# Attention, gated MLP and soft mixture on one core: rounding the weights a tick sooner, sums, turn and products with v of eight attention phases a tick later

## The chip, the cores and the metric

The kernel runs on one core of one Trainium2 chip. Its engines work side by side, each on its own queue of instructions: TensorE (PE, matmuls; PEld is its weight load), VectorE (DVE), ScalarE (ACT), GpSimd (POOL) and SyncE (SP), which only issues DMAs. They wait for each other by semaphores. The metric is the device time of one execution in microseconds, as the median of several runs.

## The reference

Three stages in a row, all in float32:

```python
scores = scale * np.matmul(q, k.transpose(0, 1, 3, 2))       # q, k, v: (4, 8, 576, 64)
scores = np.where(block_i >= block_j, scores, -1e9)          # blocks of 64 positions
attn = np.exp(scores - scores.max(-1, keepdims=True))
attn = attn / (attn.sum(-1, keepdims=True) + 1e-09)
x = (attn @ v).transpose(0, 2, 1, 3).reshape(2304, 512)

h = x @ w_in                                                 # (512, 2048)
g = np.where(h >= 1, h, np.where(h <= -1, 0.0, (h + 1) ** 2 / 4))
x = g @ w_out                                                # (2048, 512)

logits = x @ phi                                             # 32 slots, 8 experts of 4
d = softmax(logits, axis=0); slot_input = d.T @ x
slot_out[e] = np.maximum(slot_input[e] @ w1[e], 0) @ w2[e]   # w1: (512, 1024), w2: (1024, 512)
out = softmax(logits, axis=1) @ slot_out
```

## The kernel before

The kernel is written as five programs, one for each engine, all of which walk through the same numbered **ticks** (`TICKS`, 203 of them) and do in each tick what tables say. The tables are the order: no scheduler moves anything. Where two engines meet, a semaphore makes the later one wait, so a tick has no fixed time and engines may be ticks apart.

**Attention** is cut into 48 phases (`PHASE`). A phase is some blocks of 64 query positions of one pair of heads, or of two pairs ("paired": phases 0 to 7, six blocks of up to 192 keys; phases 8 to 23 have three blocks of up to 384). For phase a:
- `scores(a)`, TensorE, tick `SC[a]`: q by k into banks 0 and 1. It waits until both halves of the exponentials of the phase before have read these banks.
- `maxima(a)`, VectorE, the same tick: the maxima of the rows, exchanged between groups of 32 partitions (`own`, `other`, `shift`).
- `exps(a, 0)` and `exps(a, 1)`, ScalarE, one and two ticks later: a half (one head of a pair) each, with the sums of the rows (`rsum`).
- `sums(a)`, VectorE (`rest`, `inv`), and `normalise(a)`, GpSimd, which multiplies the exponentials (`prob`) by `inv`: tick in `sums_at`.
- `turn(a)`, VectorE: transposes `prob` into `prob_t`, tick in `turn_at`. It waits for all of `normalise(a)`.
- `times_v(a)`, TensorE, tick `PV[a]`, banks 2 and 3; then in the same tick `copy_x(a)` on ScalarE (the rounded part `x_hi`) and `split_x(a)` on VectorE (the rest `x_lo`).

Phases 0 to 3 come ahead of the MLP. Phases 4 to 11 have a phase every 4 ticks (`SC` = 6, 10, ... 34), phase 12 is at tick 38, and from there a phase comes every 3 or 4 ticks.

**The MLP** begins at tick `M0` = 7. The 2304 tokens are six units of 384, the 2048 hidden columns 16 blocks of 128, so it has 96 steps i of two ticks each. In tick 7 + 2i TensorE does `first(i)` (12 matmuls into bank 7; it waits until `gate(i-1)` of ScalarE has read that bank), ScalarE `gate(i)` (`g_a`) and VectorE `gate(i)` (`g_full`, two instructions). In tick 8 + 2i ScalarE does `split_g(i)` (`g_hi`), VectorE `split_g(i)` (`g_lo`), and TensorE `second(i-2)` (9 matmuls). Float32 products are made of rounded parts, hi by hi, lo by hi and hi by lo.

**The weights** come raw. During unit 0 ScalarE rounds block f (`split_w`: `w_hi` from `w_raw`, tick in `split_w_at`) and VectorE makes the rest (`split_w_lo`: `w_lo`, the same table; for blocks 0 to 3 GpSimd does it). Eight blocks (`HOME`) stay in SBUF. The eight others (`STREAM` = 4, 6, 8, 10, 12, 13, 14, 15) share a ring of four slots: blocks 12 to 15 are loaded by `load_raw` once `second(4)`, `second(6)`, `second(8)`, `second(10)` have read the slot's old block (ticks 20, 24, 28, 32). `keep_split` writes the parts of the ring's blocks to DRAM (`w_scr`), from where the later units load them.

**Side work** of a finished unit u (turn of y, `part`, `sum`, `turn_d`, `slots`) is laid into ticks of the next unit by a loop that skips every tick which is in `PV` or follows one. It uses the banks 2 and 3 in turn, as the products with v do. `side_turn_d` on TensorE (L763) is followed by two copies on VectorE (L1178 `d_tok`, L1179 `l_tok`).

Within a tick the order is that of the `if` lines in each program: on VectorE gate or split_g, maxima, sums, turn, split_x, split_w_lo, side work; on ScalarE gate or split_g, exps, copy_x, split_w, side work; on TensorE first or second, scores, times_v, side work.

Of the kernel before, what the change touches and what calls it, by code (L numbers as in the profile page):

```python
# [27 lines left out]
def build(nc, qk, v, qk_a, v_a, w_mlp, phi, w1, w2, out):  # L28
    pairs, _, _, S = qk.shape
    D = v.shape[-1]  # L30
    FF = w_mlp.shape[0]
# [19 lines left out]
    with ExitStack() as ctx:  # L51
# [51 lines left out]
        STREAM = [f for f in range(FF) if f not in HOME]  # L103
# [89 lines left out]
        PHASES = len(PHASE)  # L193
# [25 lines left out]
        PRO_PHASES = 4  # L219
        M0 = PRO_PHASES + 3  # L220
# [5 lines left out]
        SC = []  # L226
# [2 lines left out]
            SC.append(a if k < 0 else M0 - 1 + (4 * k if k < 8 else 32 + (k - 8) * 119 // 35))  # L229
        early = lambda a: a < PRO_PHASES  # L230
        scores_at = {SC[a]: a for a in range(PHASES)}
        sums_at = {SC[a] + (1 if early(a) else 3): a for a in range(PHASES)}
        turn_at = {SC[a] + (2 if early(a) else 6 if a < 12 else 5): a for a in range(PHASES)}
        PV = [SC[a] + (3 if early(a) else 8 if a < 12 else 7) for a in range(PHASES)]
        pv_at = {PV[a]: a for a in range(PHASES)}
        exps_at = {}
        for a in range(PHASES):
            for hd in range(2):
                exps_at.setdefault(SC[a] if early(a) else SC[a] + 1 + hd, []).append((a, hd))
        split_w_at = {M0 + 2 * f - 5 if f else M0 - 4: f for f in range(FF)}  # L240
        side_base = lambda u: M0 + 2 * FF * (u + 1)
        turn_y_at, part_at, sum_at, turn_d_at, slots_at = {}, {}, {}, {}, {}
        for u in range(UNITS - 1):
            t = M0 + 2 * FF * (u + 1) + 4
            for table, key, distance in [(turn_y_at, (u, 0), 1), (turn_y_at, (u, 1), 1), (turn_y_at, (u, 2), 1),
                                         (part_at, u, 2), (sum_at, u, 2), (turn_d_at, u, 4), (slots_at, u, 2)]:
                t += distance
                while t in PV or t - 1 in PV:
                    t += 1
# [20 lines left out]
        for t in range(TICKS):  # L270
# [6 lines left out]
            if t in scores_at:  # L277
                a = scores_at[t]
# [92 lines left out]
        X_NEED = [X_DONE(LAST_PHASE[u]) for u in range(UNITS)]  # L371
        assert all(PV[LAST_PHASE[u]] < first_tick(FF * u) for u in range(UNITS))
        W_SPLIT = lambda f: 4 * (f + 1)
        POOL_SPLITS = 4
        pool_split_at = {PRO_PHASES + f: f for f in range(POOL_SPLITS)}
        H_DONE = lambda i: i + 1
        X_FREE = lambda u: H_DONE(FF * (u - N_X + 1) - 1)
        assert all(PV[a] > first_tick(FF * (u - N_X + 1) - 1) for a in range(PHASES) for u in units_of(a) if u >= N_X)
        T_DONE = lambda i: 2 * i + 1
# [61 lines left out]
        def sp_program():  # L441
# [102 lines left out]
            for u in range(UNITS):  # L544
                for n, f in enumerate(STREAM):
                    if n >= N_RING:
                        loads_at[second_tick(FF * u + STREAM[n - N_RING])] = (u, f)
                    elif u:
                        loads_at[second_tick(FF * (u - 1) + STREAM[n - N_RING])] = (u, f)
            keep_at = {t + 4: f for t, f in split_w_at.items() if f in STREAM}  # L550
            expert_at = {}
            for n in range(2, 6):
                expert_at[second_tick(last * FF + HOME[2 * (n - 2) + 1])] = [n]
            t = first_tick(FF * last) + 2
# [5 lines left out]
            qk_at = {SC[LAST_OF[w - N_QK]] + 1: w for w in range(4, len(VISITS))}  # L560
            v_at = {PV[LAST_OF[v_before(w)]] + (1 if w > 5 else 4): w for w in range(4, len(VISITS))}

# [12 lines left out]
            for t in range(TICKS):  # L575
                if t in loads_at:
                    u, f = loads_at[t]
# [447 lines left out]
        def dve_program():  # L1025
# [99 lines left out]
            def split_w_lo(f):  # L1125
                s = slot_of(f)
                dve.wait_ge(s_whi, f + 1)
                if f == POOL_SPLITS:
                    dve.wait_ge(s_wlo, W_SPLIT(f - 1))
                for half in range(2):  # L1130
                    dve.tensor_tensor(lo_slot[s][:, half, :], raw_slot[s][:, half, :],  # L1131
                                      hi_slot[s][:, half, :].bitcast(F32), ALU.subtract).then_inc(s_wlo, 2)
# [70 lines left out]
            for t in range(TICKS):  # L1203
                i, odd = divmod(t - M0, 2)
                if t - 1 in sum_at:
                    side_total(sum_at[t - 1])
                if 0 <= i < MLP_STEPS and not odd:
                    gate(i)
                if 0 <= i < MLP_STEPS and odd:
                    split_g(i)  # L1210
                if t in scores_at and t != M0 - 1:
                    maxima(scores_at[t])
                if t in turn_at and PRO_PHASES - 1 <= t < M0:
                    turn(turn_at[t])
                if t in sums_at:
                    sums(sums_at[t])
                    if early(sums_at[t]):
                        normalise(sums_at[t])
                if t in turn_at and not PRO_PHASES - 1 <= t < M0:
                    turn(turn_at[t])  # L1220
                if t == PRO_PHASES + 1:
                    split_x(0)
                    split_x(1)
                if t in pv_at and t >= PRO_PHASES + 1:
                    split_x(pv_at[t])
                if t == M0 - 1:
                    maxima(scores_at[t])
                if t in split_w_at and split_w_at[t] >= POOL_SPLITS:
                    split_w_lo(split_w_at[t])
                if t in evacuate_at:  # L1230
                    evacuate_y(evacuate_at[t])
                if t in part_at:
                    side_partial(part_at[t])
                if t in sum_at:
                    side_maximum(sum_at[t])
                if t in turn_d_at:
                    side_turn_d(turn_d_at[t])
                if t in slots_at:
                    side_slots(slots_at[t])
# [63 lines left out]
        def pool_program():  # L1303
# [38 lines left out]
            for t in range(TICKS):  # L1342
# [4 lines left out]
                if t == M0 + 27:  # L1347
                    selections()

        sp_program()  # L1350
        pool_program()
        act_program()
# [36 lines left out]
```

## Time and profile before

| | us |
|---|---|
| median of 3 runs | 664.11 (662.53 to 664.24) |
| the profiled execution | 662.39 |
| its span | 661.1 |
| TensorE busy | 612.2 (93%) |
| VectorE busy | 438.8 (66%) |
| ScalarE busy | 275.4 (42%) |
| GpSimd busy | 138.7 (21%) |

The span is the time from the first to the last instruction that the profile shows. A row of a timeline has the start, the duration from there, the engine, the line of the kernel, the operation, what is written from what, and, in brackets, how long the engine had been idle before it and whose end released it. Matmuls overlap in the pipeline, so the step from one start to the next is their true cost. Where neighbours of one line are merged into one row, xN is their count.

### The profile page before, as it was taken

The numbers are of one execution on the slowest core, as the hardware profiler recorded it, in microseconds if no ns is written. First come the engines' busy times: TensorE is split into PE (matmuls) and PEld (weight loads), VectorE is DVE, ScalarE is ACT, GpSimd is POOL, SyncE is SP. The second block draws the span as 40 slices with busy tenths as digits, with TensorE's granted clock in tenths as the row PEclk, the third lists the DMA queues.
The fourth block names the chain that finished last, engine by engine and source line by source line (L and its number), as shares of the span: only waits on it lengthen the run. The fifth ranks groups of instructions, "written<-read, shape, count | busy, mean of one in ns | idle before, by whom it ended". The sixth has DMA issues, their size and how long they took to land.

```text
span 661.1 us, 20068 instructions
## 1 busy us (share of the span) xinstructions
PE 612.2 (93%) x8189; PEld 494.5 (75%) x8189; DVE 438.8 (66%) x1248; ACT 275.4 (42%) x913; POOL 138.7 (21%) x297
## 2 busy tenths in 40 slices
PE   4778898799998999999999999999999999999973
PEld 3676787688886888887888888888888988974321
DVE  3778888777776787687776876777685444434223
ACT  5756555354553444434344343454332332230112
POOL 0363241533232314112212122122131000000000
PEclk9998999899998999999999999999999999998997
DMA  8664466593454681454653254652432799685958
GB/s 331 214 203 169 153 195 227 182 342 87 138 183 142 189 263 45 149 169 146 187 190 98 91 180 144 222 182 62 152 114 85 294 431 396 255 334 221 386 208 286
DMA packets 36844, 132.97 MB, mean 201 GB/s; under 512 B 5136, under 2 KB 5136, under 8 KB 35088
## 3 DMA queue, kind: packets, MB, share of 16 engines
q1 hardware_dynamic: 36000, 130.37, 56.4%
q8 instruction: 65, 1.06, 0.6%
q10 hardware_dynamic: 752, 1.31, 0.6%
q14 instruction: 27, 0.22, 0.1%
HBM read 118.55 MB, written 13.11 MB: 199 GB/s over the span
## 4 chain that ended last, share of the span: by engine, by line
PE 76%; DVE 9%; ACT 5%; issue 3%; DMA 3%; SPq 1%; POOL 1%; ACTq 0%; DVEq 0%
PE banks L692 10%; PE banks L714 9%; PE banks L694 9%; PE banks L715 9%; PE banks L716 9%; PE banks L693 9%; PE banks L668 8%; PE banks L636 6%; ACT prob L920 3%; DMA w_sb<-w 2%; PE banks L785 2%; DVE w_lo L1131 1%; DVE other L1049 1%; PE banks L731 1%; DVE own L1032 1%
## 5 line engine op out<-in xcount | busy, mean ns | idle before, releaser
L1310 POOL TENSOR_SCALAR prob<-prob,inv 128x224 f32<-128x224 f32 (+7 forms) x240 | 119.8, 519 | 330.3 <-DVE inv L1080 330.3
L692 PE MATMUL banks<-x_hi,w_hi 128*128 128x384 f32 x384 | 135.6, 353 | 1.0 <-ACT g_a L942 1.0
L694 PE MATMUL banks<-x_hi,w_lo 128*128 128x384 f32 x384 | 130.0, 339 | 0.0
L693 PE MATMUL banks<-x_lo,w_hi 128*128 128x384 f32 x384 | 129.6, 337 | 0.0
L920 ACT ACTIVATE prob<-banks,shift 128x224 f32<-128x224 f32 (+8 forms) x264 | 102.2, 405 | 39.7 <-DVE shift L1054 33.8
L1113 DVE SCALAR_TENSOR_TENSOR g_full<-g_a 128x384 f32<-128x384 f32 x96 | 55.0, 573 | 94.4 <-ACT g_a L942 94.4
L714 PE MATMUL banks<-w_hi,g_hi 128*128 128x512 f32 x288 | 116.8, 406 | 0.0
L716 PE MATMUL banks<-w_hi,g_lo 128*128 128x512 f32 x288 | 113.8, 395 | 0.0
L715 PE MATMUL banks<-w_lo,g_hi 128*128 128x512 f32 x288 | 113.6, 394 | 0.0
L942 ACT ACTIVATE g_a<-banks,small 128x384 f32<-128x384 f32 x96 | 55.9, 582 | 131.6 <-PE banks L694 131.6
L692 PEld LDWEIGHTS banks<-x_hi,w_hi 128*128 128x128 f32 x384 | 72.7, 189 | 9.2 <-issue 4.6
L949 ACT ACTIVATE g_hi<-g_full 128x384 fp32r<-128x384 f32 x96 | 50.4, 525 | 67.4 <-DVE g_full L1116 66.9
L668 PEld LDWEIGHTS banks<-prob_t,v_sb 64*64 64x64 f32 x3232 | 58.0, 139 | 23.2 <-issue 23.0
L693 PEld LDWEIGHTS banks<-x_lo,w_hi 128*128 128x128 f32 x384 | 72.9, 190 | 2.4
L694 PEld LDWEIGHTS banks<-x_hi,w_lo 128*128 128x128 f32 x384 | 72.6, 189 | 0.0
L668 PE MATMUL banks<-prob_t,v_sb 64*64 64x32 f32 (+2 forms) x3232 | 63.5, 230 | 6.6 <-issue 4.0
L1122 DVE SCALAR_TENSOR_TENSOR g_lo<-g_full,g_hi 128x384 fp32r<-128x384 f32 x96 | 52.5, 547 | 24.7 <-ACT g_hi L949 24.6
L714 PEld LDWEIGHTS banks<-w_hi,g_hi 128*128 128x128 f32 x288 | 54.3, 189 | 14.9 <-issue 4.8
L716 PEld LDWEIGHTS banks<-w_hi,g_lo 128*128 128x128 f32 x288 | 54.2, 188 | 11.9
L1100 DVE STREAM_TRANSPOSE prob_t<-prob 128x256 f32<-128x256 f32 (+3 forms) x132 | 59.4, 499 | 5.2 <-POOL prob L1310 5.2
L715 PEld LDWEIGHTS banks<-w_lo,g_hi 128*128 128x128 f32 x288 | 54.3, 188 | 9.1
L1116 DVE SCALAR_TENSOR_TENSOR g_full<-g_a,g_full 128x384 f32<-128x384 f32 x96 | 56.2, 586 | 3.3
(117 smaller groups left out, 615.0 us busy)
## 6 DMA issues: line engine op xcount, KB each, us to landing
w_lo<-w_scr SPq DMA_DIRECT2D x40, 512.0 KB, 3.3
w_hi<-w_scr SPq DMA_DIRECT2D x40, 512.0 KB, 4.8
w_sb<-w SPq DMA_DIRECT2D x7, 2048.0 KB, 12.8
qk_sb<-qk SPq DMA_DIRECT2D x32, 384.0 KB, 4.2
w_sb<-w SPq DMA_DIRECT2D x21, 512.0 KB, 9.9
v_sb<-v SPq DMA_DIRECT2D x32, 288.0 KB, 4.5
w_raw<-w_mlp SPq DMA_DIRECT2D x16, 512.0 KB, 6.3
v_sb<-v SPq DMA_DIRECT2D x32, 192.0 KB, 3.5
```

Of the source, the lines that this page charges most:

```text
L668: mm = pe.matmul(bank[64 * hd:64 * hd + 64, b0 + half, 32 * (c0 + n0):32 * (c0 + nb)], v_sb[v_slot(w)][rows, VISITS[w][2] * i + j, hd, :], ...
L692: pe.matmul(o, wh, xh, start=(c == 0), stop=False)
L693: pe.matmul(o, wh, xl, start=False, stop=False)
L694: mm = pe.matmul(o, wl, xh, start=False, stop=(c == DC - 1))
L714: pe.matmul(o, gh, wh, start=(f == 0), stop=False)
L715: pe.matmul(o, gh, wl, start=False, stop=False)
L716: mm = pe.matmul(o, gl, wh, start=False, stop=(f == FF - 1))
L920: act.activation(prob_of(a)[:, hd, c0:c1], bank[:, bank_of["scores", a, hd], c0:c1], ACT.Exp, bias=shift[:, a % 2, hd, n:n + 1], scale=SCA ...
L942: act.activation(g_a[:, i % 2, :], bank[:, 7, 0:U], ACT.Relu, bias=quarter, scale=0.25).then_inc(s_ga, 1)
L1100: dve.transpose(dst[:, :, j0:j0 + nb * b + 1:nb, :], src).then_inc(s_pt, 1)
L1116: dve.scalar_tensor_tensor(out=g, in0=w, scalar=0.25, in1=g, op0=ALU.subtract, op1=ALU.max).then_inc(s_gv, 1)
L1310: pool.tensor_scalar(v_, v_, inv[:, s, hd, n:n + 1], 1.0, ALU.mult, ALU.mult).then_inc(s_norm, 1)
```

## The change

The weights are rounded by ScalarE one tick sooner (blocks 2 to 15; blocks 0 and 1 stay in ticks 3 and 4), in ticks 7 + 2j instead of 8 + 2j. VectorE's part keeps its ticks, in a table of its own, and so does `keep_split`. For phases 4 to 11 sums and normalise, turn, and products with v with what follows them each come one tick later. The sums then fall into the tick of the next phase's maxima and stand behind them, the turn into the tick of a gate, and the products with v into the tick behind the scores.

```diff
@@ -229,15 +229,16 @@
-        sums_at = {SC[a] + (1 if early(a) else 3): a for a in range(PHASES)}
-        turn_at = {SC[a] + (2 if early(a) else 6 if a < 12 else 5): a for a in range(PHASES)}
-        PV = [SC[a] + (3 if early(a) else 8 if a < 12 else 7) for a in range(PHASES)]
+        sums_at = {SC[a] + (1 if early(a) else 4 if a < 12 else 3): a for a in range(PHASES)}
+        turn_at = {SC[a] + (2 if early(a) else 7 if a < 12 else 5): a for a in range(PHASES)}
+        PV = [SC[a] + (3 if early(a) else 9 if a < 12 else 7) for a in range(PHASES)]
...
-        split_w_at = {M0 + 2 * f - 5 if f else M0 - 4: f for f in range(FF)}
+        split_w_at = {M0 + 2 * f - 6 if f > 1 else PRO_PHASES - 1 + f: f for f in range(FF)}
+        split_w_lo_at = {M0 + 2 * f - 5: f for f in range(FF)}
@@ -547,7 +548,7 @@
-            keep_at = {t + 4: f for t, f in split_w_at.items() if f in STREAM}
+            keep_at = {t + 4: f for t, f in split_w_lo_at.items() if f in STREAM}
@@ -1225,8 +1226,8 @@
-                if t in split_w_at and split_w_at[t] >= POOL_SPLITS:
-                    split_w_lo(split_w_at[t])
+                if t in split_w_lo_at and split_w_lo_at[t] >= POOL_SPLITS:
+                    split_w_lo(split_w_lo_at[t])
```

The side work of unit 0 moves with `PV`: turn of y from ticks 44, 47, 50 to 47, 50, 53; part from 53 to 57; sum from 57 to 60; turn_d from 61 to 64; slots from 64 to 67. That of later units stays. The lines of the changed kernel are one higher from L241 on.

VectorE, one round between two maxima, before (L1113 and L1116 are the gate, L1122 g_lo, L1100 the turn, L1131 w_lo, L1073 to L1080 the sums, L1032 the next maxima):

```order
L1122 SCALAR_TENSOR_TENSOR g_lo<-g_full,g_hi 128x384
...
L1100 STREAM_TRANSPOSE prob_t_127<-prob_125 128x2x3x32
L1131 TENSOR_TENSOR w_lo_94<-w_raw_93,w_hi_95 128x512 x2
L1113 SCALAR_TENSOR_TENSOR g_full<-g_a 128x384
L1116 SCALAR_TENSOR_TENSOR g_full<-g_a,g_full 128x384
L1073 TENSOR_TENSOR rest<-rsum 32x12 x4
L1077 SCALAR_TENSOR_TENSOR inv<-rsum,rest 128x12
L1080 RECIPROCAL inv<-inv 128x12
L1122 SCALAR_TENSOR_TENSOR g_lo<-g_full,g_hi 128x384
L1032 TENSOR_REDUCE own<-banks 128x4 x3
```

and of the changed kernel at the same place:

```order
L1123 SCALAR_TENSOR_TENSOR g_lo<-g_full,g_hi 128x384
L1132 TENSOR_TENSOR w_lo_94<-w_raw_93,w_hi_95 128x512 x2
L1114 SCALAR_TENSOR_TENSOR g_full<-g_a 128x384
L1117 SCALAR_TENSOR_TENSOR g_full<-g_a,g_full 128x384
L1101 STREAM_TRANSPOSE prob_t_127<-prob_125 128x2x32
...
L1123 SCALAR_TENSOR_TENSOR g_lo<-g_full,g_hi 128x384
L1033 TENSOR_REDUCE own<-banks 128x4 x3
L1050 TENSOR_SCALAR other<-own 32x12 x4
L1055 SCALAR_TENSOR_TENSOR shift<-own,other 128x12
L1074 TENSOR_TENSOR rest<-rsum 32x12 x4
```

The turn has gone from ahead of w_lo to behind the gate, and the sums from ahead of the maxima to behind them.

ScalarE around the rounding of block 15 (w_hi_113; the rows of prob are the exponentials of phase 10, first one half, then the other; L931 is copy_x), before:

```order
L942 ACTIVATE g_a<-banks,small 128x384
L920 ACTIVATE prob_124,rsum<-banks,shift 128x128
...
L949 ACTIVATE g_hi<-g_full 128x384
L920 ACTIVATE prob_124,rsum<-banks,shift 128x128
L920 ACTIVATE prob_124,rsum<-banks,shift 128x160
L920 ACTIVATE prob_124,rsum<-banks,shift 128x192
L936 ACTIVATE w_hi_113<-w_raw_111 128x1024
L942 ACTIVATE g_a<-banks,small 128x384
```

and changed:

```order
L943 ACTIVATE g_a<-banks,small 128x384
L921 ACTIVATE prob_124,rsum<-banks,shift 128x128
...
L932 ACTIVATE x_hi_76<-banks 128x2x3x32
L937 ACTIVATE w_hi_113<-w_raw_111 128x1024
L950 ACTIVATE g_hi<-g_full 128x384
L921 ACTIVATE prob_124,rsum<-banks,shift 128x128
L921 ACTIVATE prob_124,rsum<-banks,shift 128x160
L921 ACTIVATE prob_124,rsum<-banks,shift 128x192
L943 ACTIVATE g_a<-banks,small 128x384
```

The rounding stands between the two halves of the exponentials, ahead of g_hi, instead of behind both.

VectorE around the copies that follow side_turn_d of unit 0, before:

```order
L1113 SCALAR_TENSOR_TENSOR g_full<-g_a 128x384
L1116 SCALAR_TENSOR_TENSOR g_full<-g_a,g_full 128x384
L1036 TENSOR_REDUCE own<-banks 128x2 x3
L1049 TENSOR_SCALAR other<-own 32x2x3 x4
L1054 SCALAR_TENSOR_TENSOR shift<-own,other 128x2x3
L1073 TENSOR_TENSOR rest<-rsum 32x2x3 x4
L1077 SCALAR_TENSOR_TENSOR inv<-rsum,rest 128x2x3
L1080 RECIPROCAL inv<-inv 128x2x3
L1178 COPY d_tok<-banks 128x96
L1179 COPY l_tok<-banks 128x96
```

and changed:

```order
L1101 STREAM_TRANSPOSE prob_t_126<-prob_124 128x12x32
L1123 SCALAR_TENSOR_TENSOR g_lo<-g_full,g_hi 128x384
L1074 TENSOR_TENSOR rest<-rsum 32x2x3 x4
L1078 SCALAR_TENSOR_TENSOR inv<-rsum,rest 128x2x3
L1081 RECIPROCAL inv<-inv 128x2x3
L1179 COPY d_tok<-banks 128x96
L1180 COPY l_tok<-banks 128x96
```

Gate and maxima no longer stand in the copies' own tick.

## Rows read from the trace of the kernel before

**Rows 1.** Stretches: us, busy time (count) by engine, PEclk granted, DMA share, GB/s

```profile
210.00:530.00 320.00, 319.91 (x4675) 265.41 (x4674) 233.29 (x675) 133.63 (x419) 70.51 (x126) 1.00 0.48 157
...
122.00:124.00 2.00, 2.00 (x9) 2.00 (x8) 1.06 (x5) 0.00 (x0) 1.57 (x6) 0.54 0.62 171
```

**Rows 2.** Waits of TensorE, whole span: us in total, times, longest us

```profile
PE banks L636 <- ACT prob L920: 11.8, 7, 2.9
...
PE banks L668 <- issue: 5.4, 3, 3.6
```

**Rows 3.** Timeline of TensorE, 40 to 149 us; last, its instruction packets, 118.75 to 119.00

```profile
40.86 1.23 PE L636 MATMUL banks<-qk_two 64*32 64x32 f32 x96 [2.37 <-ACT prob L920]
...
79.47 1.18 PE L636 MATMUL banks<-qk_sb 64*32 64x128 f32 x48 [2.15 <-ACT prob L920]
...
115.39 1.05 PE L636 MATMUL banks<-qk_sb 64*32 64x128 f32 x48 [0.99 <-ACT prob L920]
...
121.04 0.30 PE L668 MATMUL banks<-prob_t,v_sb 64*64 64x32 f32 x4 [3.60 <-issue]
...
129.20 0.39 PE L714 MATMUL banks<-w_hi,g_hi 128*128 128x512 f32 x1
...
131.37 1.04 PE L636 MATMUL banks<-qk_sb 64*32 64x128 f32 x48
...
148.51 1.05 PE L636 MATMUL banks<-qk_sb 64*32 64x128 f32 x48
...
q8 instruction: 1, 0.02, 24.0%
```

**Rows 4.** Timeline of VectorE: one w_lo, then a round from maxima to maxima

```profile
48.93 1.29 DVE L1131 TENSOR_TENSOR w_lo<-w_raw,w_hi 128x512 fp32r<-128x512 f32 x2
...
71.45 1.07 DVE L1032 TENSOR_REDUCE own<-banks 128x4 f32<-128x128 f32 x3
...
73.97 0.61 DVE L1105 TENSOR_TENSOR x_lo<-banks,x_hi 128x192 fp32r<-128x192 f32 x2
...
75.86 0.55 DVE L1113 SCALAR_TENSOR_TENSOR g_full<-g_a 128x384 f32<-128x384 f32 x1
...
78.06 1.27 DVE L1100 STREAM_TRANSPOSE prob_t<-prob 128x64 f32<-128x64 f32 x6
80.37 1.29 DVE L1131 TENSOR_TENSOR w_lo<-w_raw,w_hi 128x512 fp32r<-128x512 f32 x2 [1.05 <-ACT w_hi L936]
...
82.76 0.74 DVE L1073 TENSOR_TENSOR rest<-rsum 32x12 f32<-32x12 f32 x4
...
84.30 1.27 DVE L1036 TENSOR_REDUCE own<-banks 128x2 f32<-128x256 f32 x3
```

**Rows 5.** Timeline of ScalarE, the same round, and block 15's rounding

```profile
77.03 0.52 ACT L949 ACTIVATE g_hi<-g_full 128x384 fp32r<-128x384 f32 x1 [1.06 <-DVE g_full L1116]
...
79.20 1.08 ACT L936 ACTIVATE w_hi<-w_raw 128x1024 fp32r<-128x1024 f32 x1
80.14 0.60 ACT L942 ACTIVATE g_a<-banks,small 128x384 f32<-128x384 f32 x1
...
115.13 1.06 ACT L936 ACTIVATE w_hi<-w_raw 128x1024 fp32r<-128x1024 f32 x1
```

**Rows 6.** Timeline of GpSimd: one instruction beside w_lo, and a whole normalisation of 12

```profile
48.95 1.34 POOL L1310 TENSOR_SCALAR prob<-prob,inv 128x32 f32<-128x32 f32 x1
...
58.37 4.18 POOL L1310 TENSOR_SCALAR prob<-prob,inv 128x32 f32<-128x32 f32 x12 [6.86 <-DVE inv L1080]
```

**Rows 7.** The load of raw block 15: its issue (ns, start us) and its landing

```profile
L474 SPq DMA_DIRECT2D w_raw<-w_mlp x1: 339/339/339, 110.2 to 110.2; - x1
...
DMA to landing us min/median/max: 4.0/4.0/4.0
```

**Rows 8.** Timeline of TensorE around the copies of unit 0's turn_d

```profile
204.26 1.93 PE L668 MATMUL banks<-prob_t,v_sb 64*64 64x96 f32 x48 [2.56 <-DVE l_tok L1179]
...
208.96 0.39 PE L714 MATMUL banks<-w_hi,g_hi 128*128 128x512 f32 x1
```

## The prediction

> **What bounds the kernel now.** I read the stretches first, then TensorE's waits, then its timeline, and last one round of VectorE, ScalarE and GpSimd. From 210 to 530 us TensorE is busy 319.9 of 320 us at full granted clock [rows 1]. Nothing the change moves lies there, so whatever it wins or loses must show before about 215 us, and from there everything shifts rigidly with TensorE (the loads of the tail are issued behind TensorE's progress). Before that stretch TensorE's longest wait is that of the scores for the exponentials of the phase before, 11.8 us in 7 pieces; 5.4 us more are waits in front of products with v, with no releaser [rows 2].
>
> The scores of phase 8 start at 79.47 and those of phase 11 at 115.39 [rows 3]: 35.9 us for three rounds of 4 ticks, 12.0 each. TensorE's own work in a round is four blocks of about 2.1 (one is 129.20 to 131.37), some 1.05 of scores and 1.05 of products with v: 10.5 us. So it is not TensorE that sets the round. VectorE's round from maxima to maxima is 71.45 to 84.30, 12.85 us [rows 4], and it holds only two gaps. One is the 1.05 before w_lo at 80.37, which waits for ScalarE's w_hi; that one stands behind the second half of the exponentials (77.03 to 79.20, then w_hi 79.20 to 80.14) [rows 5]. The other is 0.6 ahead of g_lo. The closed chain now is: exponentials, w_hi, w_lo, gate, sums, g_lo, maxima, x_lo, w_lo, gate, g_hi, exponentials.
>
> **The change, part by part.** Nothing is added or removed; phases 4 to 11 only get another order.
>
> *Rounding a tick sooner, sums behind the maxima.* The new closed chain, in durations of [rows 4, 5]: maxima 2.52 (71.45 to 73.97), sums and g_lo 1.54 (82.76 to 84.30), w_lo and gate 2.39 (80.37 to 82.76, of which gate is 1.17, as 75.86 to ScalarE's g_hi at 77.03), g_hi and exponentials 2.17, g_a 0.6, gate 1.17, transposes 1.27. That is 11.7. x_lo (0.5), one g_lo and the second w_lo now run beside the 2.8 us of ScalarE's part. Two corrections. The maxima no longer run beside GpSimd's normalisation, which I take at 0.2 in their favour: 11.5. Against it, the normalisation starts about 1.7 us later in the round, behind maxima and sums, and must be done before the transposes. It takes 4.18 for 12 instructions [rows 6], and about 6.5 us lie between its start and the transposes, now filled with w_lo, gate, g_lo, w_lo and gate, which all read two SBUF tensors. One row shows what that does: beside the two w_lo that start at 48.93, one GpSimd instruction took 1.34 instead of about 0.35 [rows 4, 6]. I let GpSimd finish one instruction per VectorE instruction of that kind (one in all for a pair of w_lo) and three per free us: 10 or 11 of the 12 are done when the transposes could start, so they wait 0.5. A round with 12 such instructions becomes 12.0 (bounds: 11.5 without any wait, 12.9 if GpSimd moves only in the free time). Phases 8 to 11 have six, and nothing waits: 11.05.
>
> Start: w_hi of block 3 now stands between the two halves of phase 4's exponentials, so the scores of phase 5 go from 40.86 to about 41.8. VectorE then does gate, g_lo and, at 44.7, the maxima, no longer behind sums. From maxima to the next scores are 2.3 + 1.13 + 1.3 + 1.17 + 2.17 = 8.1: phase 6 at 52.8, phase 8 two rounds later at 76.8, against 79.47: 2.7 sooner. To phase 11 come 11.4 (half a phase then has three exponentials instead of six; I estimate 0.6 less of the 1.7), 11.7 and 11.05, 34.15 against 35.9: another 1.75. Gain here **4.4** (bounds 1.5 and 7).
>
> *A new wait, at block 15.* The ring's last raw block is loaded only when second(10) has let go of its slot, in the tick *behind* the one in which ScalarE now rounds it. Before, it was issued at 110.2 and landed 4.0 later [rows 7], and ScalarE came to it at 115.13 [rows 5]. Now ScalarE reaches w_hi(15) at about 108, and second(10) ends near 106.1: the block lands at 109.5 to 110.3 (3.2 to 4.0). Behind w_hi(15) are queued g_hi(12) and the exponentials of phase 10, which the scores of phase 11 wait for, and VectorE's g_lo(12). Since g_hi(12) had to wait for its gate until 109.3 anyway, the cost is 1.2 to 2.0: **-1.6**. Blocks 12 to 14 land with time to spare (block 14 at 97 to 99 for a rounding near 101). keep_split follows VectorE's part, which stays; SP meets load_raw(15) ahead of the load of v instead of behind it, at no cost.
>
> *Behind phase 11.* From 115.39 to 148.51 (scores of phases 11 to 14) 33.1 us pass [rows 3], with the 3.6 us wait inside the products with v of phase 9 and, behind it, a granted clock of 0.54 [rows 1]: from 121.04 to 129.20 pass 8.2, where three blocks and a rest are worth 6.5, so 1.7 more. The wait ends about 2 us after an instruction packet of TensorE lands (118.75 to 119.00) [rows 3]; I read it as instructions that came late because scores and products with v, 96 matmuls, went by in 2 us while the DMA engines were full. Now a block of twelve (2.1 us) stands between the two, at the same packet, so I take 0.5 for it (bounds 0 and 5.3). But VectorE is further behind TensorE here than it was: the products of phase 9 wait 0.35 for their transposes, the scores of phase 13 wait 0.95, because the sums now stand in front of the gate that releases the exponentials, and the products of phase 11 wait 1.2, because in that tick VectorE does gate, maxima of 13, sums of 12 and the transposes of 11 (1.8 + 2.3 + 1.1 + 1.3 = 6.5 against 5.2 of TensorE). In all 27.8 of TensorE's work less these stalls, 33.1 - 3.6 - 1.7, plus 0.5 + 0.35 + 0.95 + 1.2, is 30.8: **+2.3**.
>
> *Side work of unit 0.* Since it avoids the ticks of products with v, all of it moves three ticks or four back. The wait of 2.56 us at 204.26 is products with v behind side_turn_d, whose copies stood behind gate, maxima and sums of the same tick. In its new tick VectorE has g_lo and sums ahead of the copies (done about 5.1 after first(28)), and TensorE has first(29) and scores ahead of the next products (5.6). So the wait goes, and the slow clock behind it: from 204.26 to 208.96 pass 4.7 where 3.1 are due [rows 8]. **+4.2** (bounds 2.5, if another piece of VectorE is late, and 4.2).
>
> Sum: 4.4 - 1.6 + 2.3 + 4.2 = 9.3, less 0.3 for a slow clock behind the 2 to 2.6 us that TensorE stands idle ahead of the scores of phase 11 (2.56 let it fall, 2.37 ahead of 40.86 did not). The profiled execution took 662.39 with a span of 661.1, so 662.4 - 9.0 = 653.4. The median of the three runs is 1.7 above that execution; I add nothing for it, since what differed there is not seen. **Forecast 653.4 us.**
>
> **A rule weighed.** The Trainium skill, "SBUF — State Buffer" (Who interferes with whom), says that a VectorE instruction with two SBUF inputs and a GpSimd instruction that reads SBUF exclude each other for a whole instruction. The 1.34 agrees with that. Whether GpSimd gets a turn after each VectorE instruction is what decides here, and it gives the fourth rival below.
>
> **Rivals.**
> - *Better, 15%:* GpSimd is in time, so rounds are 11.5 and the gain to phase 8 doubles: 2.5 to 3 more, 650.5.
> - *The late instructions come back in full, 12%:* the DMA engines have block 15, v and two kept blocks to move in the same 8 us. Then 5.3 return, of which 0.95 hides behind the wait of phase 13: 657.3. For it: the burst starts at the same event. Against it: the 2.1 us of distance.
> - *GpSimd moves only in free time, 14%:* rounds of 12.9, about as now; the gain up to phase 11 falls from 4.4 to about 1: 656.8.
> - *Slower, 4%:* GpSimd and VectorE take turns in full and each pays for the other. Between sums and transposes VectorE then has 1.3 + 1.2 + 0.5 + 1.3 + 1.2 = 5.5 beside GpSimd's 4.2: the transposes start at 3.4 + 9.7 = 13.1, and the round is 14.7; with six instructions it is 12.9. Four rounds lose 2.7 each against my sum and two 1.85, so 653.4 + 14.5 = 668. It decides from a round of about 14.2 on. Against it: w_lo beside GpSimd took 1.36 with x_lo's share taken off its 1.89, hardly more than the 1.22 without [rows 4].
>
> **How the numbers follow.** The forecast's case has 55%, from 651.5 to 655.5. The range of 8 in 10 takes in the better case and the two worse ones that still gain: 649.5 to 659. A measurement of this kernel can tell about 0.3%, 2 us. Faster by more than that: 55 + 15 + 12 + 14 = 96, less 3 for two of the worse cases meeting: 93%. Within 0.3%: 4%. Slower: 3%.
>
> **What would show it.** Right: scores of phase 8 near 77 and of phase 11 near 112.5; a wait of w_hi for a DMA once, at block 15, of 1.5 to 2.5 us; VectorE's round near 12.0 with waits of the transposes for GpSimd of about 0.5; no wait of products with v for l_tok; two short new waits at phases 11 and 13; the stretch that was 210 to 530 unchanged in length. Wrong: rounds of 12.9 (then GpSimd, in its rows beside w_lo and the gate), a wait of 3 us or more inside products with v, or a stall of ScalarE before block 14 or earlier.

## The result, and the profile after

The changed kernel takes **655.09 us** as the median of 4 runs (653.09 to 657.75), the kernel before 663.32 (661.52 to 664.24, 4 runs): a ratio of 0.9879, with 95% between 0.9841 and 0.9916. The profiled execution is the slowest of the four: 657.75 us with a span of 656.4, against 662.39 and 661.1 before. The forecast was 653.4, in a range of 649.5 to 659. Lines of the changed kernel are one higher than before (L637 for L636).

| start of the scores of phase | 5 | 8 | 11 | 12 | 14 | 21 | span |
|---|---|---|---|---|---|---|---|
| before | 40.86 | 79.47 | 115.39 | 131.37 | 148.51 | 222.87 | 661.1 |
| after | 42.13 | 77.48 | 114.11 | 126.36 | 145.65 | 217.24 | 656.4 |
| sooner | -1.27 | 1.99 | 1.28 | 5.01 | 2.86 | 5.63 | 4.7 |

From the scores of phase 21 to the end both kernels do the same work, 438.2 us before and 439.2 after; in the kernels of the next section it is 435.6 to 440.0. So a span carries a scatter of some 2 us either way that has nothing to do with the change, and the starts at phase 21 compare more finely than the totals. The medians carry the total.

The stretches first, answering to [rows 1]: us of the stretch, its length, then the busy time (count) of PE, PEld, DVE, ACT and POOL, the granted clock, DMA share and GB/s.

```profile
215.00:530.00 315.00, 314.81 (x4569) 262.07 (x4567) 226.00 (x651) 131.09 (x406) 67.52 (x120) 1.00 0.49 161
```
```profile
42.00:44.00 2.00, 1.87 (x97) 1.62 (x97) 1.46 (x2) 1.41 (x2) 0.97 (x2) 0.57 0.62 236
44.00:46.00 2.00, 2.00 (x8) 2.00 (x9) 1.43 (x4) 0.52 (x1) 0.00 (x0) 0.58 0.55 140
...
114.00:116.00 2.00, 1.89 (x49) 1.30 (x49) 1.97 (x6) 0.71 (x2) 0.00 (x0) 0.50 1.02 416
116.00:118.00 2.00, 2.00 (x8) 2.00 (x9) 2.00 (x7) 0.25 (x1) 0.00 (x0) 0.66 0.94 293
...
122.00:124.00 2.00, 2.00 (x13) 1.96 (x12) 0.62 (x2) 1.49 (x7) 2.00 (x6) 1.00 0.33 76
206.00:210.00 4.00, 2.82 (x101) 2.15 (x100) 3.77 (x15) 0.85 (x3) 1.77 (x4) 1.00 0.50 197
```

and of the kernel before:

```profile
54.00:56.00 2.00, 2.00 (x112) 1.72 (x94) 1.33 (x3) 1.04 (x2) 0.00 (x0) 0.50 0.03 8
...
206.00:208.00 2.00, 2.00 (x18) 1.94 (x12) 0.36 (x1) 0.33 (x1) 0.47 (x2) 0.62 0.23 46
```

The long stretch is TensorE's, as before. A granted clock of 0.50 is the lower of TensorE's two levels (1.2 GHz), 1.00 the upper (2.4 GHz), and a value between them is a stretch with both. Up to 230 us the kernel before has the low clock in three places (54 to 58, 122 to 126 and 204 to 208), the changed one in two (42 to 46 and 114 to 118). TensorE's waits, to set beside [rows 2] (total us, times, longest):

```profile
PE banks L637 <- ACT prob L921: 7.1, 6, 2.6
...
PE banks L669 <- issue: 4.5, 6, 1.5
```

The timeline of TensorE at the places of [rows 3] and [rows 8] (the row of 42.13 is cut off at the end of the stretch asked for; the 96 scores of that phase take 1.77 us, at the low clock):

```profile
42.13 1.12 PE L637 MATMUL banks<-qk_two 64*32 64x32 f32 x64 [2.58 <-ACT prob L921]
...
77.48 1.05 PE L637 MATMUL banks<-qk_sb 64*32 64x128 f32 x48 [1.14 <-ACT prob L921]
...
93.29 1.00 PE L669 MATMUL banks<-prob_t,v_sb 64*64 64x96 f32 x48 [1.25 <-issue]
...
114.11 1.86 PE L637 MATMUL banks<-qk_sb 64*32 64x128 f32 x48 [2.13 <-ACT prob L921]
...
118.87 1.09 PE L669 MATMUL banks<-prob_t,v_sb 64*64 64x96 f32 x48
...
126.36 0.88 PE L637 MATMUL banks<-qk_sb 64*32 64x128 f32 x40
...
141.54 1.09 PE L669 MATMUL banks<-prob_t,v_sb 64*64 64x96 f32 x48 [1.10 <-issue]
143.40 0.47 PE L715 MATMUL banks<-w_hi,g_hi 128*128 128x512 f32 x1 [0.76 <-ACT y_tok L957]
...
145.65 1.05 PE L637 MATMUL banks<-qk_sb 64*32 64x128 f32 x48
...
208.58 1.09 PE L669 MATMUL banks<-prob_t,v_sb 64*64 64x96 f32 x48 [1.18 <-DVE l_tok L1180]
```

The 3.60 us inside the products with v of phase 9 are gone (118.87, no wait). The 2.13 us before the scores of phase 11 come from ScalarE's wait for the raw block 15, the first row of its timeline here; the second row belongs to the waits at 141.54 and 143.40:

```profile
111.37 1.06 ACT L937 ACTIVATE w_hi<-w_raw 128x1024 fp32r<-128x1024 f32 x1 [3.19 <-DMA w_raw<-w_mlp]
...
141.53 0.37 ACT L921 ACTIVATE prob<-banks,shift 128x128 f32<-128x128 f32 x1 [4.08 <-DVE prob_t L1101]
```

VectorE, at the places that answer to [rows 4] and further back:

```profile
67.40 1.28 DVE L1101 STREAM_TRANSPOSE prob_t<-prob 128x64 f32<-128x64 f32 x6 [0.80 <-POOL prob L1311]
...
69.04 1.08 DVE L1033 TENSOR_REDUCE own<-banks 128x4 f32<-128x128 f32 x3
...
79.53 1.27 DVE L1101 STREAM_TRANSPOSE prob_t<-prob 128x64 f32<-128x64 f32 x6 [0.54 <-POOL prob L1311]
...
81.17 1.27 DVE L1037 TENSOR_REDUCE own<-banks 128x2 f32<-128x256 f32 x3
...
91.81 1.27 DVE L1101 STREAM_TRANSPOSE prob_t<-prob 128x64 f32<-128x64 f32 x6 [1.41 <-POOL prob L1311]
...
140.17 1.27 DVE L1101 STREAM_TRANSPOSE prob_t<-prob 128x256 f32<-128x256 f32 x3
...
205.22 1.30 DVE L1101 STREAM_TRANSPOSE prob_t<-prob 128x256 f32<-128x256 f32 x3 [1.05 <-POOL prob L1311]
```

and GpSimd's whole normalisations, to set beside the 4.18 us of [rows 6]:

```profile
60.46 6.91 POOL L1311 TENSOR_SCALAR prob<-prob,inv 128x32 f32<-128x32 f32 x12 [5.07 <-DVE inv L1081]
...
84.76 7.01 POOL L1311 TENSOR_SCALAR prob<-prob,inv 128x32 f32<-128x32 f32 x12 [5.26 <-DVE inv L1081]
```

The round from maxima to maxima is now 12.1 us (69.04 to 81.17), and in each round the transposes wait for GpSimd. Five of the six waits that the profile calls "issue" in front of products with v (0.16 to 1.25 us) are waits for transposes as well: those of phase 7 start at 91.81 and take 1.27, so they end at 93.08, and the products start at 93.29; at 140.17 plus 1.27 and 141.54 it is the same. (The sixth, 1.47 us at 29.66, lies ahead of the MLP and is there before too.) The fourth experiment bears it out for those in the rounds.

### The profile page after: what moved, and what is told of

It is laid out like the page before. It is cut to its first block, busy times and chain, and to the rows that moved or that the text cites. A ratio compares the mean times of both kernels' runs of the same rounds, so it can differ in the third digit from the quotient of the medians.

```text
span 656.4 us, 20068 instructions
## 1 busy us (share of the span) xinstructions
PE 611.8 (93%) x8189; PEld 492.6 (75%) x8189; DVE 435.5 (66%) x1248; ACT 275.0 (42%) x913; POOL 153.3 (23%) x297
## 3 DMA queue, kind: packets, MB, share of 16 engines
q10 hardware_dynamic: 752, 1.31, 0.6%
## 4 chain that ended last, share of the span: by engine, by line
PE 75%; DVE 8%; POOL 5%; ACT 4%; DMA 3%; issue 2%; SPq 1%; ACTq 0%
PE banks L715 10%; PE banks L693 9%; PE banks L717 9%; PE banks L716 9%; PE banks L695 9%; PE banks L694 9%; PE banks L669 8%; PE banks L637 6%; POOL prob L1311 5%; DMA w_sb<-w 3%; PE banks L786 2%; ACT prob L921 2%; DVE prob_t L1101 1%; PE banks L732 1%; DVE own L1037 1%
## 5 line engine op out<-in xcount | busy, mean ns | idle before, releaser
L1311 POOL TENSOR_SCALAR prob<-prob,inv 128x224 f32<-128x224 f32 (+7 forms) x240 | 134.8, 581 | 312.1 <-DVE inv L1081 312.1
L669 PEld LDWEIGHTS banks<-prob_t,v_sb 64*64 64x64 f32 x3232 | 56.6, 137 | 20.1 <-issue 20.1
L669 PE MATMUL banks<-prob_t,v_sb 64*64 64x32 f32 (+2 forms) x3232 | 61.4, 227 | 4.2 <-issue 3.0
```

Source lines behind the costliest of these rows:

```text
L669: mm = pe.matmul(bank[64 * hd:64 * hd + 64, b0 + half, 32 * (c0 + n0):32 * (c0 + nb)], v_sb[v_slot(w)][rows, VISITS[w][2] * i + j, hd, :], ...
L1311: pool.tensor_scalar(v_, v_, inv[:, s, hd, n:n + 1], 1.0, ALU.mult, ALU.mult).then_inc(s_norm, 1)
```

## The experiments

All of them change only the tables of ticks, except the fourth. Each time stands against runs of the kernel before in the same series.

**1. Rounding alone.** The changed kernel, with the attention tables of before:

```diff
-        sums_at = {... 4 if a < 12 ...}; turn_at = {... 7 if a < 12 ...}; PV = [... 9 if a < 12 ...]
+        sums_at = {... 3 ...};           turn_at = {... 6 if a < 12 ...}; PV = [... 8 if a < 12 ...]
```

> The rounding one tick sooner alone; sums, turn, products with v and the side work of unit 0 as before. Theory (the round was held by w_lo, which waited for w_hi behind the exponentials): the 1.05 us wait ahead of w_lo goes and GpSimd, early in the round, holds nobody, so the rounds of phases 5 to 8 are about 11.8 us instead of 12.85. The wait of ScalarE for raw block 15 is there, 2 to 3 us. The 3.6 us wait inside the products with v of phase 9 with the slow clock behind it and the 2.56 us wait for the copies of turn_d stay. Whole: 2 to 5 us less than before. Rival (the rounding gains only together with the later sums): rounds stay at 12.8 and the time is that of before or worse by the wait for block 15.

Measured 657.71 against 661.81, ratio 0.9934 (0.9909 to 0.9958). TensorE's timeline of this kernel:

```profile
57.03 0.43 PE L669 MATMUL banks<-prob_t,v_sb 64*64 64x64 f32 x16 [1.93 <-issue]
...
67.48 1.23 PE L637 MATMUL banks<-qk_two 64*32 64x32 f32 x96
78.52 1.17 PE L637 MATMUL banks<-qk_sb 64*32 64x128 f32 x48 [0.31 <-ACT prob L921]
89.43 1.05 PE L637 MATMUL banks<-qk_sb 64*32 64x128 f32 x48 [0.24 <-ACT prob L921]
...
118.39 0.43 PE L669 MATMUL banks<-prob_t,v_sb 64*64 64x32 f32 x4 [1.50 <-issue]
```

and, of VectorE's, two of the maxima:

```profile
70.64 1.07 DVE L1033 TENSOR_REDUCE own<-banks 128x4 f32<-128x128 f32 x3
...
82.19 1.27 DVE L1037 TENSOR_REDUCE own<-banks 128x2 f32<-128x256 f32 x3
```

VectorE's maxima of phases 5 to 9 are 11.4, 13.8, 11.6 and 11.5 us apart, so three of the four rounds are 0.5 to 0.8 shorter than with the later sums and transposes (12.0 to 12.3), and no transposes of these rounds wait for GpSimd. The 11.0 and 10.9 us between the scores at 67.48, 78.52 and 89.43 make the rounds look shorter than they are: they follow a round of 14.3, in which TensorE stood 1.93 us inside the products with v of phase 4 (57.03) and then had a clock of 0.50 from 58 to 60. (In experiment 5, with the old rounding, the scores behind such a round are 11.1 apart too, and the next ones 12.1.) These products stand right behind scores, as those of phase 9 do, and they stop in the same way in every kernel here that has the old place of the products: 0.38 us before, 1.93 here, 2.00 in experiment 5 and 1.66 in experiment 6. With the later place they don't stop in the middle. So at phase 8 this kernel is 1.0 us behind the changed one (78.52 and 77.48), though its rounds are shorter. It also brings the wait at block 15, 2.4 us of ScalarE. The wait inside the products with v of phase 9 comes back, 1.50 us; the granted clock is 0.50 from 116 to 122, from before that wait on, behind the 2.59 us ahead of the scores of phase 11. At phase 21 this kernel is 3.8 us ahead of before (219.06).

**2. Attention tables alone.** The kernel before, with the three lines 4, 7, 9 of the changed one.

> Sums, turn and products with v of phases 4 to 11 one tick later (and so the side work of unit 0 three or four), rounding as before. Theory: w_hi stays behind the second half of the exponentials and VectorE has neither sums nor turn to do while it waits for it, so the round is g_hi and exponentials 2.2, w_hi 1.0, w_lo, gate, turn, g_lo 4.2, maxima, sums, w_lo, gate 5.7: about 13 us, no gain. The wait inside the products with v of phase 9 goes (5.3 us with its slow clock) as a block of twelve matmuls now stands between scores and products, the wait of the exponentials of phase 13 for turn(11) costs about 2, and the side work gives 1 to 2. No wait for block 15. Whole: 2 to 5 us less than before. Rival (the gain of the full change is in the rounds only): slower than before by 1 to 3.

Measured 658.18, ratio 0.9947 (0.9927 to 0.9967). The largest waits of VectorE for ScalarE's rounding, and of ScalarE for the transposes, in its list of waits:

```profile
DVE w_lo L1131 <- ACT w_hi L936: 11.3, 6, 2.2
...
ACT prob L920 <- DVE prob_t L1100: 4.1, 1, 4.1
```

The rounds of phases 5 to 8 take 12.7 to 13.2 us, and the three behind them 12.4 to 12.7 where before they took 11.8 to 12.1: in the old place of the rounding the later sums and turn do nothing for the first rounds and cost 1.6 us in the next, and the scores of phase 11 start at 117.21, 1.8 later than before. The gain (2.7 us at phase 21, scores there at 220.15) lies behind phase 11: no wait of several microseconds inside products with v, and l_tok down to 1.2. The 4.1 us of ScalarE come with these tables.

The two parts together: 3.8 + 2.7 = 6.5 us at phase 21, where the whole change has 5.6; and by the medians 0.66% and 0.53%, where the whole has 1.21%. They add up within the scatter. At phase 21 that is in part chance, as the wait inside the products of phase 4 was 0.38 us in the execution before and 1.93 in that of experiment 1.

**3. Block 15 at its old tick.** The changed kernel, with

```diff
-        split_w_at = {M0 + 2 * f - 6 if f > 1 else ...}
+        split_w_at = {M0 + 2 * f - (5 if f == FF - 1 else 6) if f > 1 else ...}
```

> The changed kernel with block 15 alone rounded in its old tick. Theory: the 3.2 us wait of ScalarE for the raw block and the 2.1 us wait of TensorE ahead of the scores of phase 11, with the slow clock behind it (1.7 us), go; scores of phase 11 start 1.5 to 2 us sooner. VectorE and ScalarE are close behind, so some of it is given back by phase 13. Whole: 1.5 to 3 us less than the changed kernel. Rival (the wait is hidden by the chain through VectorE): same time as the changed kernel.

Measured 654.02, ratio 0.9892 (0.9847 to 0.9937), not told apart from the changed kernel's. TensorE's timeline of this kernel:

```profile
112.03 1.05 PE L637 MATMUL banks<-qk_sb 64*32 64x128 f32 x48 [0.35 <-ACT prob L921]
...
139.28 1.09 PE L669 MATMUL banks<-prob_t,v_sb 64*64 64x96 f32 x48 [1.03 <-issue]
141.13 0.77 PE L715 MATMUL banks<-w_hi,g_hi 128*128 128x512 f32 x1 [0.76 <-ACT y_tok L957]
141.70 0.63 PE L716 MATMUL banks<-w_lo,g_hi 128*128 128x512 f32 x1
```

The scores of phase 11 start 2.1 us sooner than in the changed kernel, and the products at 139.28 are still 2.26 us sooner. Then, behind the same two short waits as in the changed kernel, the clock falls (0.50 from 142 to 144; the matmul at 141.70 takes 0.63, where the changed kernel's at 143.70 takes 0.39), and at phase 14 only 0.7 is left. But 0.3 of both leads is there from phase 8 on (77.16 and 77.48), ahead of block 15: from phase 10 to phase 11 pass 11.18 us here and 12.97 in the changed kernel. So the price of block 15 is 1.8 to 2.0 us. The clock takes most of it back in this execution; whether it does so in the others, whose times don't show the gain either, is not known.

**4. Half of GpSimd's work in the rounds.** The changed kernel, but in phases 4 to 7 GpSimd normalises only one of the two heads; the exponentials of the other go on undivided, so this kernel leaves out work and gives another output:

```diff
-                for hd in range(2):
+                half = a < PRO_PHASES + 4
+                for hd in range(1 if half else 2):
...
-                        ....then_inc(s_norm, 1)
+                        ....then_inc(s_norm, 2 if half else 1)
```

> The changed kernel with GpSimd normalising only one head of the pair in phases 4 to 7 (6 instructions instead of 12); the other head of these phases is left unnormalised, so that work is left out. Theory (GpSimd beside VectorE's instructions with two SBUF inputs takes 6.9 us instead of 4.2 and holds the turn): the waits of the turn of 0.8, 0.8, 0.5 and 1.4 us go, the rounds of phases 5 to 8 fall from 12.0 to 11.3 to 11.5, the time by 1.5 to 3 us. Rival (TensorE bounds these rounds as it waits only 0.4 to 1.1 for the exponentials): rounds fall by no more than 0.3 and the time by less than 1.

Measured 651.73, ratio 0.9851 (0.9803 to 0.9899). GpSimd and, in the next fence, VectorE of this kernel:

```profile
70.10 4.32 POOL L1312 TENSOR_SCALAR prob<-prob,inv 128x32 f32<-128x32 f32 x6 [7.10 <-DVE inv L1081]
```
```profile
70.15 1.31 DVE L1132 TENSOR_TENSOR w_lo<-w_raw,w_hi 128x512 fp32r<-128x512 f32 x2 [0.22 <-issue]
...
76.42 1.27 DVE L1101 STREAM_TRANSPOSE prob_t<-prob 128x64 f32<-128x64 f32 x6
```

Rounds become 10.8 to 11.3, phase 11 starts at 109.64 and phase 21 at 212.72, both 4.5 us sooner than in the changed kernel, of which 0.6 is there at phase 5, before the edit acts. The waits of the transposes in the rounds are gone, and so are the "issue" waits up to phase 9, which settles whose they were. GpSimd's length in the rounds is what the changed kernel pays there. Its six instructions take 4.0 to 4.3 us, 0.66 to 0.72 each, in the company of w_lo and the gates; w_lo doesn't get shorter (1.31).

**5. Products with v of phase 9 one tick later, alone.** The kernel before, with `PV` = `(9 if a == 9 else 8)` for phases 4 to 11, which parts these products from the scores of phase 11 by a block of twelve matmuls.

> The kernel before with the products with v of phase 9 alone one tick later (and its copy and split), so that a block of twelve matmuls stands between the scores of phase 11 and them. Theory (the instructions came late because 96 small matmuls went by in 2 us): no wait of 3.6 us inside the products, no slow clock behind it; the scores of phase 12 start 4.5 to 5.5 us sooner than 131.37, that is near 126.5, and the time falls by 3.5 to 5.5. Rival (the transfers hold the instructions back whatever TensorE does): a wait of 1.5 to 3.6 us stays and the time falls by less than 2.

Measured 656.75 against 661.55, ratio 0.9935 (0.9918 to 0.9952). Its timeline of TensorE, and its stretches (columns as above):

```profile
57.35 0.43 PE L668 MATMUL banks<-prob_t,v_sb 64*64 64x64 f32 x16 [2.00 <-issue]
...
118.51 0.89 PE L668 MATMUL banks<-prob_t,v_sb 64*64 64x96 f32 x31
120.29 0.44 PE L668 MATMUL banks<-prob_t,v_sb 64*64 64x96 f32 x17 [0.89 <-issue]
```
```profile
117.00:119.00 2.00, 2.00 (x34) 1.75 (x36) 1.80 (x8) 0.87 (x2) 0.00 (x0) 1.00 0.93 324
119.00:121.00 2.00, 1.11 (x37) 0.84 (x30) 1.93 (x7) 0.20 (x1) 1.62 (x4) 1.00 0.17 57
121.00:123.00 2.00, 2.00 (x10) 1.63 (x9) 1.84 (x7) 0.62 (x3) 1.85 (x5) 1.00 0.04 8
```

The wait shrinks from 3.60 to 0.89 us and the clock stays at 1.00. From the scores of phase 11 to those of phase 12 pass 12.29 us, where before it was 15.98. One moved tick is worth 3.7 us there. The DMA engines are as full as ever (0.93 from 117 to 119), so their load alone is not what makes the long wait. In phase 4, whose products were left right behind the scores, the wait of 2.00 us stands. In this execution an instruction packet lands at 117.75 to 118.00, and TensorE goes on 2.3 us after the end of that.

**6. The side work of unit 0 alone.** The kernel before, with the loop that lays out side work made to skip as if `PV` were the changed one: `while t in PV or t - 1 in PV or (u == 0 and t < 47)`.

> The kernel before with only the side work of unit 0 three or four ticks later, where the full change puts it. Theory: the wait for the copies of turn_d falls from 2.6 to 1.1 or 1.2 us and does not vanish, because in its new tick the transposes of phase 18 wait 1.05 us for GpSimd, and the slow clock behind it goes (1.6 us): from the scores of phase 14 to those of phase 21 pass about 71.6 us instead of 74.4; time 2 to 3 us less. Rival (the gain there came from the rest of the change): 74 us, same time as before.

Measured 658.06, ratio 0.9958 (0.9939 to 0.9977). From phase 14 to phase 21 pass 71.59 us, to the hundredth what the changed kernel has, against 74.36 before. The wait for l_tok is 1.2 here as there. The 3.3 us inside the products of phase 9 stay, as they should:

```profile
120.17 0.43 PE L668 MATMUL banks<-prob_t,v_sb 64*64 64x32 f32 x4 [3.32 <-issue]
```

**7. Sums and turn back, the rest kept.** From what the runs above show, the later sums and turn cost more than they bring, the rounding and the later products with v are what gains, and block 15 wants its old tick. The changed kernel with `sums_at` 3, `turn_at` 6, `PV` 9, and the third experiment's `split_w_at`.

> Rounding one tick sooner except block 15, products with v of phases 4 to 11 (and the side work) one tick later, but sums and turn in their old ticks. Theory: GpSimd has its time again, the turn waits for nothing, the exponentials of phase 13 do not wait for turn(11), block 15 is in time, and the late instructions stay away: rounds of 11.0 to 11.5, scores of phase 11 near 109.5, those of phase 14 near 140.5, those of phase 21 near 212; 3 to 5 us less than the full change, about 650. Rival (the sums behind the maxima are what shortens the round, since the maxima start 1.1 sooner): rounds of 11.8 or more and no better than the full change without its wait for block 15.

Measured **647.35 us** (646.40 to 648.36), ratio 0.9794 (0.977 to 0.9819). It beats both kernels. GpSimd, and TensorE's waits:

```profile
68.02 5.52 POOL L1311 TENSOR_SCALAR prob<-prob,inv 128x32 f32<-128x32 f32 x12 [6.49 <-DVE inv L1081]
```
```profile
PE banks L637 <- ACT prob L921: 5.7, 5, 3.5
...
PE banks L669 <- issue: 1.9, 2, 1.5
PE banks L669 <- DVE l_tok L1180: 1.2, 1, 1.2
```

The scores start at 41.73, 76.36, 109.56, 120.77, 138.49 and 210.12 (phases 5, 8, 11, 12, 14, 21): 4.5 us ahead of the changed kernel at phase 11, 7.1 at phases 14 and 21. The stall of ScalarE for `prob_t` (4.08) and that of block 15 (0.4 left) are gone.

**8. Two more edits on top of it:** block 3 rounded at its old tick too, and turn_d of unit 0 three ticks later, so that its copies meet no late transposes.

> As the kernel with only the products later, and also block 3 rounded in its old tick (the first half of the exponentials of phase 4 is then not followed by it) and the turn of d of unit 0 in tick 67, slots in tick 70. Theory: scores of phase 5 one us sooner, which the rounds behind keep, and the 1.2 us wait for the copies goes: 1 to 2 us less than the kernel with only the products later, 648.5 to 649.5. Rival: TensorE's idle time is used up elsewhere and both are within 0.5 us.

Measured 647.7 us (646.52 to 648.09), ratio 0.9796 (0.9772 to 0.982): no better. The wait for l_tok is gone and phase 21 starts at 208.29, 1.8 us sooner, but the span is only 0.8 shorter (645.2 and 646.0) and the medians are equal within their scatter. The two edits pull in different ways. With block 3 at its old tick the scores of phase 5 start 1.3 us sooner (40.39), but those of phase 6 wait 3.30 us and start 0.75 later than in experiment 7 (53.72 and 52.97), with a clock of 0.50 from 54 to 58, and 0.6 to 0.7 of this is still there at phases 11 and 14 (110.22 and 139.11). From phase 14 to 21, where the second edit acts, 2.4 us are gained. What takes 1 us of it back behind phase 21 was not followed up.

## Why the prediction was right and wrong, point by point

The sign was right, and the time of 655.09 lies in the range, 1.7 us above the forecast. But at phase 21 the changed kernel was to be 9.0 us ahead and is 5.6 in the profiled execution. The missing 3.4 have three places: 1.2 up to phase 11, 0.7 up to phase 14, 1.4 in the side work. That the median is nearer than this is no merit of the sum: the forecast stood on the profiled execution before, 0.9 below that kernel's median of four, and the profiled one after is 2.7 above its own.

*The rounds.* The term of 12.0 us held (VectorE's maxima are 12.0, 12.0, 12.1 and 12.3 apart), and so did its cause, a wait of the transposes for GpSimd, forecast at 0.5 and measured at 0.80, 0.80, 0.54 and 1.41. The last was mis-sized: for the round from phase 8 to 9 I took 11.4, as phase 8 has half the exponentials; but GpSimd still had the twelve instructions of phase 7, and the transposes only waited longer for them. Two rounds forecast at 23.1 took 23.66. The start and the rounds up to phase 8 cost the rest: scores of phase 5 at 42.13 for 41.8, and of phase 8 at 77.48 for 76.8. The bound "11.5 without any wait" was a little high: in the fourth experiment, with no such waits, the maxima are 11.1, 11.1, 11.4 and 10.8 apart. The slow clock from 42 to 46 was not in the sum, and cost nothing that shows: the scores of phase 6 come 11.1 behind those of phase 5, as in experiment 1 at full clock.

*The part that I put on the gain side, sums behind the maxima, is a loss.* I worked out one new chain for rounding and sums together, and never the chain for rounding alone. Experiment 1 is that chain: 11.4 to 11.6 from maxima to maxima, but for the round with the late instructions. Experiments 3 and 7 differ in nothing but sums and turn: 0.9892 and 0.9794 of the kernel before, so the later tick costs 1%. Of the 6.5 us between the two at phase 14, 2.5 are lost up to phase 11; the rest is the stall for `prob_t` with the waits and the slow clock behind it. With the early one GpSimd finishes in 5.3 to 5.5 us and the rounds are 11.2 to 11.8.

*Block 15.* The place was right, and the price nearly so (1.6 forecast): ScalarE came to the rounding at 108.2 (108 forecast); the load was issued at 107.84 and landed 3.5 later, 1.0 to 1.8 us behind the forecast's 109.5 to 110.3, as its round began later. TensorE stood idle for 2.13, and from phase 10 to phase 11 pass 12.97 us where 11.05 and 1.6 had been put together with 0.3. Experiment 3 puts the price at 1.8 to 2.0. What failed is the allowance of 0.3 for the clock: it fell (0.50 and 0.66), and from 114.11 to 118.87 pass 4.76 where 1.05 of scores and a block of 2.1 are due, 1.6 more.

*Behind phase 11* 30.8 us were forecast from the scores of phase 11 to those of phase 14, and 31.54 measured. The terms, one by one: late instructions 0.5, measured 0; transposes of phase 9 0.35, measured 0 (0.82 in experiment 3, where block 15 doesn't hold TensorE back); wait of the scores of phase 13 0.95, measured 0; products of phase 11 1.2, measured 1.10; slow clock 0 in this term, measured 1.6; and a wait that I had not seen, 0.76. The sum with the measured terms is 31.3. **The wait not seen:** the exponentials write `prob`, which the transposes two phases before must have read. With the turn one tick later, ScalarE stands 4.08 us in front of the exponentials of phase 13 for the turn of phase 11, and the copies of y queued behind them keep TensorE waiting at 143.40. I had asked who waits for the turn as its reader, and not who waits for its buffer.

*The late instructions.* My reading was that scores and products with v back to back were the cause. Experiment 5 changes that alone: 0.89 is left of 3.60, and the clock doesn't fall. Experiment 6, which leaves them together, has 3.32. The products of phase 4 say the same: wherever they stand right behind scores they stop in the middle, for 0.38 to 2.00 us. I had not seen this second place; that it is gone is part of what the later products bring, though little against the execution before, which had only the 0.38. That the packet ends the wait is likely, not shown: in four executions the products of phase 9 go on 2.0 to 2.3 us after it has landed (before, 1, 5, 6), those of phase 4 2.1 to 2.8 after theirs. "At the same packet" was wrong for the changed kernel, where it lands at 119.75 to 120.00, after the products of phase 9 have begun without a wait. Why it lands when it does was not tried.

*The side work.* Forecast 4.2 us, measured 2.8, and by experiment 6 all of it is the moved ticks. "So the wait goes" is the step that failed: 1.18 of the 2.56 stay, as the transposes of phase 18, ahead of the copies on VectorE, wait 1.05 for GpSimd (205.22). The clock behind it did come back (1.00 from 206 to 210; before, 0.62 from 206 to 208). I had put g_lo and sums ahead of the copies and let the transposes pass as if ready.

*The rivals.* Slower by turns in full (14.7 a round): it did not occur. GpSimd's instruction costs 0.58 us in the changed kernel's rounds where it cost 0.35 (6.91 and 4.18 over 12; [rows 6] is one of the short ones, and two of the four rounds before have 5.2 and 5.3), but w_lo took 1.23 to 1.35 and each instruction of the gate 0.55 to 0.59, as before. The Trainium skill, "SBUF — State Buffer" (Who interferes with whom), has the two exclude each other for a whole instruction; for GpSimd that agrees with the rows, while VectorE hardly shows the other half. GpSimd only in free time (12.9) didn't occur either, nor did the better case of 11.5. The late instructions in full, 12%, didn't come back.

## What to carry to other kernels

Work out each part of a change on its own chain before the sum: here sooner rounding (but for block 15) and later products with v are worth 2% together, and the later sums and turn give 1% of it back. When an instruction is moved later, look for three kinds of waiters: who reads its result, who wants to write over what it reads, and what stands behind those in their queues. And a wait in front of matmuls without a releaser may be an ordinary one: compare its end with the ends on the other engines first.

## What the runs showed of the hardware that was not expected

- **The granted clock after an idle TensorE is not settled by the length of the idle time.** Behind 2.13 us (scores of phase 11, after) it fell to 0.50, and behind 2.58 (scores of phase 5, after) to 0.57; behind 2.37 (scores of phase 5, before) and 3.20 (the same place in experiment 1) it stayed at 1.00. Behind the same pair of waits (1.03 and 0.76; 1.10 and 0.76) it was 0.50 in experiment 3 and 1.00 in the changed kernel. A wait of some 2 us can cost 1.6 us more behind it, or nothing.
- **GpSimd pays and VectorE hardly does.** Twelve instructions of GpSimd took 4.18 us with little beside them, 5.2 to 5.8 beside some, and 6.9 to 7.1 beside w_lo and the gate of VectorE, which kept their own 1.23 to 1.35 (two of w_lo) and 0.55 to 0.59 us. Only beside the longer instructions of phases 8 to 10 did the two of a gate take 0.64 and 0.65.
- **A moved tick can shorten a stall of 3.6 us to 0.9** (experiment 5). The picture that fits the rows is that instructions come to TensorE in packets and a burst of 96 short matmuls in 2 us runs ahead of them; the rows show the two bursts and the packet, but not the queue between them.
